# The first group's Mish phase in two halves, two more weight pieces split by GpSimd, and a new order of work

## The edit

Pieces 18 and 19 go from the pair ScalarE and VectorE to GpSimd. The first group alone gets four table steps instead of two: Mish, exp, Mish, exp. The counts of warm-up transposes change (sum 183 to 176), and every step has a new place in the order. The functions themselves stay as they are.

```diff
-SPLIT_BY_ACT_DVE = tuple(range(20))
-SPLIT_BY_POOL = (20, 21, 22, 23)
+SPLIT_BY_ACT_DVE = tuple(range(18))
+SPLIT_BY_POOL = (18, 19, 20, 21, 22, 23)
...
-WARM = (22, 10, 28, 10, 14, 14, 17, 24, 8, 16, 20,)
+WARM = (22, 18, 14, 19, 19, 16, 9, 26, 10, 12, 11,)
...
-    "table": [(r, of) for r in ROUNDS for of in (MISH_SET, EXP_SET)][:-1],
+    "table": [(r, of, part) for r in ROUNDS for part in range(2 if r < 0 else 1) for of in (MISH_SET, EXP_SET)][:-1],
...
+        "w2_split": (5869, 7154, 7753, 8364, 8983, 10752),
```

More of the change, by code:

```diff
@@ L298 @@
 TIMES = {
-        "warm": (150, 664, 873, 1296, 1500, 1750, 2007, 3003, 3708, 4151, 4573),
-        "score": (562, 806, 1228, 2232, 2684, 3580, 4367, 4834, 5315, 6116, 6514, 9355, 9841, 11120, 12081, 12423,
[3 rows of a table removed]
-        "max": (794, 1019, 1518, 2335, 2764, 3689, 4636, 4942, 5484, 6240, 6814, 9604, 9935, 11560, 12175, 12512,
[3 rows of a table removed]
-        "exp": (851, 880, 909, 938, 967, 1001, 1146, 1180, 1214, 1349, 1483, 1576, 1817, 1857, 1896, 1977, 2555,
[9 rows of a table removed]
-        "invert": (1239, 2031, 2071, 3423, 3940, 4914, 5456, 5749, 7569, 8152, 9164, 9811, 10460, 11993, 12364,
[3 rows of a table removed]
@@ L322 @@
[L322 to L326, removed]
[7 rows of a table removed]
-        "low": (1684, 1858, 2270, 2303, 2422, 2461, 2850, 2882, 2915, 2954, 3591, 3637, 4075, 4253, 5055, 5101,
[7 rows of a table removed]
@@ L342 @@
-        "flip": (1447, 1696),
-        "turn": (2514, 3007, 3704, 4320, 5167, 5843, 6476, 7819, 9528, 9729, 10274, 10692, 12492, 12752, 13391,
[3 rows of a table removed]
-        "value": (1939, 2955, 3640, 4099, 4910, 6403, 6453, 9438, 9505, 10184, 10251, 11203, 11249, 12980, 13515,
[3 rows of a table removed]
-        "x_high": (2112, 3111, 3728, 7773, 10339, 13858, 14618, 16909, 20367, 24126, 28228, 28933, 33912, 38321,
-        42285, 44671, 45681, 49487, 53261, 56208, 60294),
-        "x_low": (2210, 3257, 3776, 8661, 10400, 13898, 14679, 17220, 20429, 24331, 28268, 28994, 34575, 38507,
@@ L354 @@
-        42437, 44711, 45864, 49979, 53322, 56618, 60334),
-        "load_q": (694, 838, 2273, 4594, 7122, 9978, 12875, 14063, 14111, 20770, 22308, 26980, 28002, 33784, 35106,
-        41549, 43163, 44805),
-        "q_first": (490,),
-        "q_high": (556, 2022, 3754, 3857, 7412, 12470, 12858, 13525, 14557, 20789, 26519, 26724, 31668, 34770,
-        41087, 42085, 43984, 45757, 47221),
-        "q_low": (734, 2110, 4015, 7041, 7979, 12605, 13403, 13700, 19656, 21641, 26645, 27261, 33263, 34923, 41441,
@@ L361 @@
-        43088, 44151, 47742, 48023),
-        "k_high": (490, 1941, 2519, 3137, 3918),
+        "warm": (150, 664, 1113, 1503, 1823, 2749, 3362, 3750, 4182, 5485, 5923),
+        "score": (562, 899, 1045, 2438, 3329, 4598, 5238, 7135, 7541, 7889, 9259, 9681, 10149, 10615, 11440, 12724,
[3 rows of a table added]
+        "max": (734, 999, 1145, 2691, 3601, 4725, 5375, 7320, 7628, 8099, 9346, 9891, 10283, 10937, 12455, 12813,
[3 rows of a table added]
+        "exp": (779, 808, 837, 865, 894, 929, 963, 997, 1057, 1097, 1326, 1427, 1572, 1646, 1800, 2241, 2768, 3076,
[9 rows of a table added]
@@ new lines @@
+        "invert": (1105, 1521, 2317, 3256, 4698, 5554, 6214, 7546, 7834, 9459, 9798, 10470, 10693, 11796, 12644,
[3 rows of a table added]
+        "scale": (1252, 1377, 13244, 13452, 27456, 27489, 43461, 43494),
+        "pad": (141, 156, 2363, 3245, 8917, 8932, 10340, 10541, 12558, 14130, 14145, 15111, 15685, 19866, 20547,
+        22220, 23097, 26685, 27148, 28273, 33824, 34247, 36278, 36478, 41348, 41832, 43762, 44437, 45763, 48962,
+        49163, 50979, 51187, 56293, 56520),
+        "high": (1380, 1524, 1612, 1686, 1720, 1760, 2408, 2443, 2477, 2569, 3403, 3613, 4737, 4783, 5594, 5639,
[7 rows of a table added]
@@ new lines @@
+        "low": (1441, 1674, 1734, 1766, 1799, 1838, 2548, 2581, 2613, 2652, 3687, 3733, 5078, 5123, 5653, 5703,
[7 rows of a table added]
+        "flip": (1306, 1449),
+        "turn": (1891, 2706, 3800, 5190, 5770, 7554, 8997, 9347, 9906, 10107, 10707, 10951, 12110, 13090, 13681,
[3 rows of a table added]
+        "value": (1755, 2681, 3252, 4538, 7481, 7965, 8016, 9604, 9894, 10361, 10538, 11523, 11569, 12802, 13815,
[3 rows of a table added]
+        "x_high": (1881, 2818, 3377, 8231, 10626, 14114, 14461, 17328, 21164, 24951, 28556, 29262, 34787, 38637,
+        42457, 45979, 46417, 50177, 53597, 56889, 60838),
@@ new lines @@
+        "x_low": (1990, 2910, 3436, 8537, 10720, 14154, 14546, 17639, 21276, 25105, 28704, 29703, 35178, 38698,
+        43042, 46019, 46478, 50239, 53658, 56950, 60878),
+        "load_q": (694, 934, 2922, 3997, 9621, 11074, 13261, 13882, 14878, 21987, 23356, 27303, 27470, 34853, 34949,
+        41695, 43825, 45508),
+        "q_first": (490,),
+        "q_high": (556, 1472, 2517, 5023, 10135, 11641, 12813, 13826, 14508, 21326, 25422, 27188, 32560, 33323,
+        40063, 42405, 43805, 46868, 47796),
@@ L363 @@
+        "q_low": (827, 2357, 3376, 9539, 10350, 12227, 13513, 14248, 20674, 23281, 27133, 27396, 34490, 34550,
+        40365, 43162, 44244, 48036, 48304),
+        "k_high": (490, 1845, 2732, 3714, 4833),
         "k_first": (425, 556),
@@ L366 @@
         "v_first": (621, 887),
[L367 to L370, removed]
-        "k_split": (2170, 2592, 3290, 4305, 10181, 10884, 11758, 12241, 21518, 21767, 24209, 25837, 40506, 41252,
-        41856, 42076),
-        "v_split": (1425, 2500, 3330, 5153, 11271, 11993, 13048, 13619, 26283, 26945, 27515, 28230, 42868, 43783,
@@ L374 @@
-        44408, 45033),
-        "g_scale": (999,),
-        "load_w": (358, 550, 598, 646, 790, 1454, 1406, 1872, 3208, 3901, 3853, 4546, 4869, 5992, 4642, 3949, 6136,
-        6237, 6189, 7296, 8020, 7170, 9067, 9930),
-        "w_high": (756, 1051, 1254, 1388, 1621, 2234, 2396, 2661, 4374, 4469, 4563, 5064, 6080, 6501, 6596, 6820,
-        7028, 7123, 7265, 7873),
-        "w_low": (1125, 1278, 1744, 1918, 2632, 2993, 3809, 4723, 5829, 6061, 6353, 6587, 6701, 6927, 7168, 7282,
-        7395, 7805, 8039, 8240),
@@ L382 @@
-        "w2_split": (8488, 9041, 9604, 10374),
-        "solu_in": (2292, 2465, 2744, 2830, 3312, 3441, 3831, 3960, 8836, 8966, 9095, 9225, 10472, 10602, 10731,
[6 rows of a table removed]
-        "softmax_exp": (3269, 4265, 9519, 11155, 16957, 18229, 24613, 25222, 31769, 32318, 38807, 39675, 46171,
-        46780, 53619, 54481, 60577, 61355),
-        "weigh": (3451, 4496, 9671, 11278, 17079, 18383, 24735, 25369, 31891, 32441, 38930, 39927, 46293, 46960,
-        53741, 54604, 60700, 61477),
-        "squares": (3603, 4811, 9823, 11430, 17232, 18536, 24888, 25522, 32044, 32593, 39082, 40079, 46445, 47112,
@@ L395 @@
-        53894, 54756, 60852, 61630),
-        "variance": (3968, 5245, 10488, 11418, 17280, 18750, 24876, 26152, 32092, 32943, 39191, 40068, 46434, 47100,
-        53995, 54858, 60901, 61618),
-        "root": (4027, 5304, 10567, 11572, 17553, 18821, 25029, 26210, 32186, 33039, 39374, 40236, 46599, 47282,
-        54130, 54927, 60994, 61772),
-        "norm_ln": (4346, 4450, 5352, 5643, 10678, 11627, 17601, 18869, 25210, 26258, 32307, 33132, 39443, 40284,
-        46768, 47395, 54177, 55029, 61042, 61819),
@@ L402 @@
-        "ln_high": (4658, 4920, 5541, 5844, 10815, 11764, 18021, 19006, 25348, 26396, 32444, 33269, 39580, 40421,
-        46972, 47801, 54590, 55317, 61179, 61957),
-        "ln_low": (4854, 5292, 5689, 5942, 11143, 11880, 18270, 19115, 25510, 26504, 32581, 33455, 39689, 40629,
-        47242, 47910, 54745, 55533, 61343, 62065),
-        "flip_ln": (4466, 4519, 5463, 5717),
-        "turn_ln": (11271, 12008, 18433, 19242, 25637, 26632, 32709, 33583, 39817, 40756, 47370, 48038, 54872,
-        55749, 61471, 62193),
@@ L409 @@
-        "solu_out": (4971, 5038, 5105, 5172, 5391, 5516, 5583, 5650, 5771, 5838, 5905, 5972, 6039, 6192, 6259, 6326,
[9 rows of a table removed]
-        "table": (6691, 8894, 14031, 16344, 21444, 23770, 28804, 31068, 35803, 37961, 43440, 45392, 50434, 52548,
-        57038, 59982, 61806),
-        "mish_in": (6609, 6740, 6871, 7002, 7133, 7264, 7396, 7527, 7658, 7789, 7920, 8051, 8182, 8313, 8445, 8576,
[9 rows of a table removed]
-        "mish": (6915, 7218, 7464, 7726, 7991, 8300, 8673, 8846, 14409, 14671, 14933, 15195, 15458, 15720, 15982,
[4 rows of a table removed]
-        "g_high": (6976, 7360, 7526, 7821, 8248, 8409, 9321, 9754, 14470, 14753, 14994, 15257, 15519, 15781, 16292,
[4 rows of a table removed]
@@ L441 @@
-        "g_low": (7108, 7508, 7918, 8180, 8601, 8774, 10048, 10303, 14536, 14819, 15060, 15322, 15585, 15847, 16907,
[4 rows of a table removed]
-        "mish_out": (8707, 9582, 9712, 9915, 10045, 10328, 10991, 11304, 11433, 11563, 11693, 11822, 11952, 12155,
[9 rows of a table removed]
-        "copy_out": (12810, 13884, 18645, 22196, 26868, 27386, 33364, 34994, 40188, 43648, 47602, 50950, 54961,
-        56830, 62052, 64073, 67232, 68268),
```

(50 more changed lines are left out.)

## The program it belongs to

```python
# q, k, v: 4 x 8 x 576 x 64; blocks of 64 keys, block_i >= block_j kept
attn = softmax(where(mask, q @ k.T / 8, -1e9)) @ v
x = attn.transpose(0, 2, 1, 3).reshape(2304, 512)
h = x @ w_in                       # 512 x 1024
solu = h * softmax(h)
ln = (solu - mean(solu)) / sqrt(var(solu) + 1e-6) * g_ln
x = ln @ w_out                     # 1024 x 512
h = x @ w2_in                      # 512 x 2048
g = h * tanh(log1p(exp(min(h, 20))))   # Mish; h > 20 kept as it is
out = g @ w2_out                   # 2048 x 512
```

## Where the time went without the edit

| what | value |
|---|---|
| median of 3 runs | 693.73 us |
| the profiled execution's own time | 695.27 us |
| its span | 693.5 us |
| granted TensorE clock, mean | 0.999 |
| TensorE busy | 680.2 us (98%) |
| VectorE busy | 387.6 us (56%) |
| ScalarE busy | 380.8 us (55%) |
| GpSimd busy | 57.8 us (8%) |
| HBM read, written | 26.74 MB, 4.72 MB |

### Profiler output for the unedited kernel

How to read it: one execution, slowest core, us unless ns; L and a number is a source line. 1 busy time by engine, 2 the same in 40 slices (tenths; PEclk the granted TensorE clock), 3 DMA queues, 4 the chain that set the end, 5 groups by cost and what they waited for, 6 DMA issues and landing times.

```text
span 693.5 us, 15527 instructions
## 1 busy us (share of the span) xinstructions
PE 680.2 (98%) x6543; PEld 461.8 (67%) x6543; DVE 387.6 (56%) x795; ACT 380.8 (55%) x809; POOL 57.8 (8%) x78
## 2 busy tenths in 40 slices
PE   8999999999999999999999999999999999999998
PEld 7668854677448855885478547874687458845873
DVE  7999978852778357323752477637543753251120
ACT  7987863674566556255655464756475544442330
POOL 0000084310000002300000000320000000000000
PEclk9999999999999999999999999999999999999999
DMA  8697745761095317800663039431640383003000
GB/s 310 178 278 201 203 96 140 174 135 31 8 161 105 99 20 129 177 1 1 125 128 54 1 70 186 92 70 31 130 84 2 62 144 85 2 8 70 16 1 30
DMA packets 151126, 66.55 MB, mean 96 GB/s; under 512 B 137488, under 2 KB 140048, under 8 KB 151056
## 3 DMA queue, kind: packets, MB, share of 16 engines
q1 hardware_dynamic: 151056, 65.56, 43.0%
HBM read 26.74 MB, written 4.72 MB: 45 GB/s over the span
## 4 chain that ended last, share of the span: by engine, by line
PE 79%; DVE 11%; DMA 5%; issue 2%; ACT 2%; POOL 1%; SPq 1%; DVEq 0%; ACTq 0%; POOLq 0%
PE banks L957 24%; PE banks L976 23%; PE banks L921 11%; PE banks L939 11%; PE banks L889 4%; PE banks L838 3%; DVE WL L1116 2%; DMA pT<-halves 2%; DVE halves L1098 2%; DVE nmax L1069 1%; PE banks L825 1%; DMA own_raw<-w 1%; DMA v_raw<-vb 1%; DMA solu<-kf 1%; DVE gT_lo L1186 1%
## 5 line engine op out<-in xcount | busy, mean ns | idle before, releaser
L957 PE MATMUL banks<-x2T_hi,WH 128*128 128x256 f16 x576 | 157.1, 273 | 0.5 <-DVE x2T_lo L1177 0.3
L957 PE MATMUL banks<-x2T_hi,WL 128*128 128x256 f16 x576 | 157.0, 273 | 0.0
L957 PE MATMUL banks<-x2T_lo,WH 128*128 128x256 f16 x576 | 157.0, 273 | 0.0
L976 PE MATMUL banks<-WH,gT_hi 128*128 128x512 f16 x288 | 109.4, 380 | 0.9 <-DVE stat L1139 0.9
L976 PE MATMUL banks<-WL,gT_hi 128*128 128x512 f16 x288 | 109.2, 379 | 0.0
L976 PE MATMUL banks<-WH,gT_lo 128*128 128x512 f16 x288 | 109.2, 379 | 0.0
L1186 DVE SCALAR_TENSOR_TENSOR gT_lo<-gbuf,gT_hi 128x512 f16<-128x512 f32 x72 | 50.9, 715 | 91.2 <-ACT gT_hi L1366 91.2
L1272 ACT ACTIVATE prob<-banks,nmax 128x64 f32<-128x64 f32 (+8 forms) x144 | 74.5, 526 | 41.7 <-DVE nmax L1069 36.7
L939 PE MATMUL banks<-lnT,WH 128*128 128x256 f16 (+1 forms) x640 | 96.4, 262 | 0.0
L1359 ACT ACTIVATE gbuf<-banks 128x512 f32<-128x512 f32 x72 | 42.8, 595 | 95.0 <-PE banks L957 89.1
L1069 DVE TENSOR_REDUCE nmax<-banks 128x1 f32<-128x320 f32 (+4 forms) x104 | 60.0, 612 | 46.2 <-PE banks L838 38.2
(11 more groups left out here) (107 smaller groups left out, 985.4 us busy)
## 6 DMA issues: line engine op xcount, KB each, us to landing
w_raw<-w SPq DMA_DIRECT2D x12, 512.0 KB, 5.4
out<-osb SPq DMA_DIRECT2D x18, 256.0 KB, 3.0
q_raw<-q SPq DMA_DIRECT2D x16, 256.0 KB, 3.6
k_raw<-k SPq DMA_DIRECT2D x12, 288.0 KB, 4.3
own_raw<-w SPq DMA_DIRECT2D x6, 512.0 KB, 6.2
v_raw<-va SPq DMA_DIRECT2D x12, 256.0 KB, 2.9
ln_raw<-w SPq DMA_DIRECT2D x4, 512.0 KB, 4.5
solu<-w SPq DMA_DIRECT2D x2, 512.0 KB, 6.6
```

The source lines that it names most:

```text
L957: mm = pe.matmul(banks[:, MI_BANK[n % 2], G * j:G * (j + 1)], w2i(b, c, m), (x2T_hi, x2T_lo)[a][:, c], start=(c == 0 and i == 0), stop=(c ...
L976: mm = pe.matmul(banks[:, MO_BANK[i]], (gT_hi, gT_lo)[a][:, m, P * i:P * (i + 1)], w2o(b, m), start=(m == 0 and term == 0), stop=(m == F2C ...
```

## Timing with the edit

Change in run time: +0.49%.

The changed kernel takes 696.67 us (median of 14 runs, 695.46 to 699.22), the kernel before 693.34 us over as many runs beside it: a ratio of 1.0049 with a 95% interval of 1.0040 to 1.0057, 3.3 us slower. The traced execution of the kernel before is a long one too, 695.27 us and 1.9 us over its median, so the 3.9 us between the two traces stand for the 3.3 us between the medians, and single gaps can differ from those of a middling execution.

A forecast was written before the change was run, and what follows sets the result against it. TensorE was taken to bound the kernel, busy 680.25 of 693.0 us. From 693.7 us, 0.9 us for fewer warm-up transposes and 0.6 us of idle time before 200 us were subtracted, giving 692.2 us, range 687.5 to 697.0.

The forecast's parts named there:

- TensorE sets the time, and only its gaps and the warm-up can shrink: Whole kernel: TensorE busy 680.25 of 693.0 us; only 12.75 us of idle gaps and 24.55 us of warm-up transposes can shrink.
- The earlier Mish phase is mostly an exchange: First group's Mish phase: much of its earlier start only moves scores 7 to 10 and values 4 to 6 behind it.
- 0.9 us from fewer warm-up transposes: TensorE's warm-up: counts sum to 176 instead of 183, so 7 x 0.134 = 0.9 us less.
- With the exps early, softmax rows come sooner: Before 200 us: earlier exps bring softmax rows sooner, so about 0.6 of TensorE's 9.4 us idle time goes.
- Two more table loads hide behind ScalarE's idle time: ScalarE: two further loads cost 2 x 1.28 = 2.6 us but should hide, as it is busy 5.95 of 10 us, 80-90 us.
- The strongest way to the other side: Mid-Mish exp table delays parts 4 to 7, GpSimd slows VectorE: 697.5 us; slower by over 0.2% given 0.27.
- Two pieces more on GpSimd: Pieces 18 and 19: two splits fewer on VectorE and ScalarE, at least 7.2 us more on GpSimd, which waited 24.5 us.

## Afterwards

### Why the prediction was wrong, and what cost the time

The prediction said 692.2 us, 1.5 us less; the changed kernel took 696.67 us, 3.3 us more than the kernel before. That this still lies inside the range of 687.5 to 697.0 us is owed to the width of the range and not to the mechanism.

The main cause: the new order puts the softmax of attention units 7 to 10 (a unit is one to four head pairs of 128 queries) inside and behind the first group's Mish phase. The values of unit 10 (the matmuls with its probabilities), the second group's second tile of 128 tokens and that tile's own softmax then come late, and TensorE, which needs them next, runs short of other work. In the trace of the changed kernel unit 9's reciprocal comes at 98.4 us where it came at 83.9, TensorE waits 3.1 us for the transposed probabilities of unit 10 at 108.4 us, and the second tile starts at 114.44 us instead of 107.53. From 60 to 130 us TensorE waits 4.2 us for attention's softmax, 0.7 us before, and 0.5 us for Mish results. Made late alone, in the kernel before and with nothing else of the change, the softmax of units 9 and 10 cost 4.2 us (697.31 us against 693.11 us); the change cost 3.3 us. That shows that it is enough for a loss of this size, though there TensorE waited at two scores for exps (3.1 us) and not at unit 10's values. A changed kernel with this softmax early again was not tried, so it isn't shown that the whole loss would go with it.

Point by point:

- *TensorE sets the time, and only its gaps and the warm-up can shrink.* Right. It is as full from 200 us on as before, and the difference lies in its gaps ahead of that, above all from 60 to 130 us, where it idles 5.5 us instead of 1.7 us.
- *The earlier Mish phase is mostly an exchange.* Right: 5.18 us earlier, 4.9 us of moved scores and values, 0.3 us left.
- *0.9 us from fewer warm-up transposes.* They fell by 1.46 us (24.55 to 23.09 us), but idle time took most of their place: up to 60 us TensorE idles 6.8 us instead of 5.7 us, and at the Mish phase the head start is 0.3 us. As a gain the term was too large; the prediction itself had VectorE and the transfers bound this stretch.
- *"With the exps early, softmax rows come sooner", 0.6 us of idle time goes.* This is the step that failed. The exps came later and not sooner. Only units 0 to 6 have theirs ahead of the Mish phase now, where units 0 to 9 had before; that of 9 comes behind it, that of 10, behind it in both, 5.4 us later, and idle time up to 200 us grew by 3.0 us (9.4 to 12.4 us) instead of falling by 0.6 us. The order of ScalarE's work, which came with the change, said so: exp 9 stood last ahead of the Mish phase before, exp 6 after.
- *Two more table loads hide behind ScalarE's idle time.* Roughly. Without the two loads the kernel took 696.51 us, a ratio of 1.0032 (1.0015 to 1.0049) to the kernel before against 1.0049 (1.0040 to 1.0057): worth 1.2 us at the middle, not told from nothing. A load itself took 1283 ns, and nothing more stands between the steps around it: Mish part 3 ends at 74.06 us, the load begins at 74.07 us and the exp at 75.37 us. The Trainium skill, "ScalarE: Activation LUTs", What ACT_TABLE_LOAD costs, has about 1283 ns for the load and a drain of about 1380 ns on top; the trace agrees on the load and shows no drain.
- *The strongest way to the other side, 697.5 us by an exp table that holds back Mish parts 4 to 7 and by GpSimd slowing VectorE, with 5 us more idle time from 70 to 120 us.* The time was near and part of the mechanism was there: 3.1 us more idle time in that stretch (4.7 against 1.6 us), and the parts were held back: with two table loads and the exps of units 7 and 8 between them, ScalarE begins part 4 10.6 us after the end of part 3, and the phase, begun 5.6 us earlier, ends at 92.2 us instead of 91.0 us, with the exps of units 9 and 10 behind it. TensorE waited for Mish results for only 0.5 us, though; what it waited for was softmax. And GpSimd is not the reason. With its splits cut to 8 of 1024 columns the changed kernel took 694.15 us and the kernel before 690.76 us, as far apart as with them.
- *Two pieces more on GpSimd.* In the new order they help: with the two pieces put back on ScalarE and VectorE, at one choice of places, the kernel took 700.83 us. In the old order they harm: given to GpSimd there, 700.57 us. Where the pieces are split can't be judged apart from the order.

Filling the wait did not help either: with two steps from behind it put into it the kernel took 697.82 us, since they were missing further on, where a wait of 3.0 us came up. How the loss divides between the late softmax, the short waits in the split Mish phase (0.2 to 0.6 us each) and the table loads stays open; the late softmax alone, in the old order, cost as much as the whole change or more (4.2 against 3.3 us, with intervals that overlap).

### What to carry to other kernels

Where an order is moved, ask of every step that is put behind the moved one who needs it next, and follow that path to its end: the early start of one phase was paid by a softmax that stood behind it. A wait that can be filled is not yet a loss that can be won back: if the filler came from behind, where it covered the next link of the same path, the wait moves there. Set the two traces side by side at points where the same work is done, not at the same step; here 5.18 us of head start at the same step were 0.3 us at equal work.

### What the runs showed of the hardware

VectorE and GpSimd can hold each other up by whole instructions. VectorE's split of a 128x1024 piece, 1.22 us alone, was on record for 3.15 us, from 75.56 us, as GpSimd's tensor_tensor had begun at 75.50 us (timelines of VectorE and GpSimd, changed kernel):

```profile
75.56 3.15 DVE L1116 SCALAR_TENSOR_TENSOR WL<-solu,WH 128x1024 f16<-128x1024 f32 x1
```

```profile
75.50 2.13 POOL L789 TENSOR_TENSOR WL<-own_raw,WH 128x1024 f16<-128x1024 f32 x1
77.71 1.91 POOL L785 TENSOR_SCALAR ln_raw<-ln_raw 128x1024 f32<-128x1024 f32 x1
```

3.15 us is the rest of GpSimd's instruction (to 77.63 us) and nearly the full 1.22 us after it; GpSimd's next, 1.05 us where it ran alone, then took 1.91 us. Not every instruction is held: the row maxima at 79.54 us took their usual 1.21 us beside GpSimd's work. The Trainium skill, "SBUF — State Buffer", Terms, calls the port pair of the two "lock-allocated, exclusive, held for the full instruction"; the trace of the split agrees. What I had not expected is that the price of GpSimd's splits in the kernel's time was the same, about 2.5 us (696.67 to 694.15 us and 693.48 to 690.76 us with them cut away), in an order where GpSimd works beside a full VectorE and in one where it mostly doesn't.

After the wait of 3.1 us TensorE's granted clock was 0.59 on average from 111.5 to 115 us, part of it at 1.2 GHz: matmuls of score 13 began 0.43 us apart instead of 0.22 us, and it and value 10 took 2.9 us instead of 1.6 us. In most runs of the changed kernel (11 of 14) the mean clock is 1.0, and they too are slower than the kernel before, so this is an effect beside the cause.
